# Routing the first batch to expert 0 inside the attention, and a new order of work between attention and the experts

### What does this kernel compute?

```python
# q, k, v (2, 8, 576, 64); f (2, 8, 576); 1152 tokens of 512; all float32
scores = q @ k.T / 8 + decay(f), causal; attn = softmax(scores); x = attn @ v   # -> (1152, 512)
logits = x @ w_gate                       # (1152, 8)
expert_idx = argmax(logits); gate_w = softmax(logits)[expert_idx]
# every expert takes its first 288 tokens, the rest of its tokens are dropped (row stays 0)
h = relu(disp[e] @ w1[e]); y = h @ w2[e]  # 8 experts, 512 -> 1024 -> 512
x = gate_w * y at the kept tokens
h = x @ w_in; g = 0 | (h + 1)**2 / 4 | h  # by h <= -1, between, h >= 1
out = g @ w_out                           # 512 -> 2048 -> 512
```

### What was edited?

The first batch's gate, one-hot rows, places, `sel` and `sx` are worked out inside the attention steps 25 to 39, in buffers of their own. Behind the attention TensorE does the first batch's gathering for two of the four banks where 12 filler matmuls stood, then the counts of both batches, then the other two banks, then the second batch. VectorE makes the second batch's `sel` and low parts ahead of the chain that ends in `dest`; before, the low parts of all ten tiles stood behind it. One weight chunk (6, the first half of the second matrix of the expert that comes second) gets a slot of its own and is cut earlier, and other cuts move to other places in the experts 1 and 2. The transposes of the sorted rows move back by some places inside expert 0. The layout of buffers moves with this. The core of the diff:

```diff
+        LENT = 6
...
-                return (FF if g % 4 < 2 else DM), g % 4
+                return (FF if g % 4 < 2 else DM), (4 if g == LENT else g % 4)
...
+            if g == LENT:
+                eng.wait_ge(x0_ps, KD)
+            elif g == LENT + 4:
+                eng.wait_ge(y_ps, KD)
+            elif g < 4 * E:
...
-        SORT_AT = {(0, 3): [0, 1], (1, 3): [2, 3], (2, 3): [4, 5], (3, 3): [6, 7], (7, 0): [8]}
+        SORT_AT = {(1, 3): [0, 1], (2, 3): [2, 3], (3, 3): [4, 5], (7, 0): [6, 7], (7, 1): [8]}
         Y_AT = 3
+        EARLY = PAIRS // 2 + 1
+        EARLY_SX = [33, 34, 35, 37, 38]
         W2_CUTS = {0: 0, 2: 1, 5: 2, 7: 3}
+        W2_AT = {(e, m): (4 * e + 2 + W2_CUTS[m] // 2, W2_CUTS[m] % 2) for e in range(3, E) for m in W2_CUTS}
+        W2_AT.update({(1, 1): (7, 0), (1, 5): (7, 1), (2, 0): (10, 1), (2, 2): (11, 0), (2, 5): (11, 1)})
...
+            sp.wait_ge(starts_sb, 1)
+            sp.wait_ge(x0_ps, KD)
...
+            pool.wait_ge(x_out, 16 * TILES)
             g.memset(x_t[:, :, N:PADN], 0.0).then_inc(pads, 1)
...
+                        if p == EARLY:
+                            pe.wait_ge(e_onehot, 1)
+                            mm(e_before, tri_b[:], onehot[:, 0:NT, :].rearrange("p t e -> p (t e)"), start=True, stop=False)
+                            for d in range(1, NT):
+                                mm(e_before[:, d * E:], ones_b[:], onehot[:, 0:NT - d, :].rearrange("p t e -> p (t e)"),
+                                   start=False, stop=(d == NT - 1))
...
-            spin(12, 3)
+            def select(i, part, blocks):
+
+                pe.wait_ge(sx_hi if part == 0 else sx_lo, i + 1)
+                if part == 0:
+                    pe.wait_ge(sel_sb, i + 1)
+                for kk in blocks:
+                    last = mm(bank(4 + kk, CAP), sx(i)[:, part, P * kk:P * kk + P], sel(i),
+                              start=(i == 0 and part == 0), stop=(i == TILES - 1 and part == 1))
+                    if i == TILES - 1 and part == 1:
+                        last.then_inc(x0_ps, 1)
+
+            for part in range(2):
+                for i in range(NT):
+                    select(i, part, (0, 1))
...
-            spin(4, 3)
...
+                for i in range(NT):
+                    select(i, part, (2, 3))
+            for part in range(2):
+                for i in range(NT, TILES):
+                    select(i, part, range(KD))
...
+            def select_hi(i, gate):
+                act.wait_ge(gates, i // NT + 1)
+                A.activation(sx(i)[:, 0].rearrange("p (h d) -> p h d", h=HEADS), rows(i), ACT.Copy,
+                             scale=gate[:, i:i + 1]).then_inc(sx_hi, 1)
...
+                if n == NT * EARLY + 3:
+                    act.wait_ge(e_steps, 3)
+                    A.activation(e_expo, e_shifted, ACT.Exp).then_inc(e_exp, 1)
+                if n in EARLY_SX:
+                    select_hi(EARLY_SX.index(n), e_gate)
...
-            act.wait_ge(gates, 1)
-            for i in range(TILES):
-                select_hi(i)
+            for i in range(NT, TILES):
+                select_hi(i, small[:, 5, :])
             for i in range(TILES):
                 scaled_rows(i)
             act.wait_ge(xr_a, TILES)
...
+                    cut_hi(LENT, 0)
+                    cut_hi(LENT, 1)
...
+                    cut_hi(LENT + 4, 0)
...
+            def compare(i, place):
+                V.tensor_scalar(sel(i), slot_f[:], place[:, i:i + 1], None, ALU.is_equal).then_inc(sel_sb, 1)
...
+            def select_lo(i, gate):
+                dve.wait_ge(sx_hi, i + 1)
+                V.scalar_tensor_tensor(out=sx(i)[:, 1].rearrange("p (h d) -> p h d", h=HEADS), in0=rows(i),
+                                       scalar=gate[:, i:i + 1],
+                                       in1=sx(i)[:, 0].bitcast(F32).rearrange("p (h d) -> p h d", h=HEADS),
+                                       op0=ALU.mult, op1=ALU.subtract).then_inc(sx_lo, 1)
...
+            def route_early(n):
+
+                logits, pick = lg[:, 0:NT, :], e_pick9[:, :, 0:E]
+                at = n - NT * EARLY
+
+                def spread(a):
+                    return a.unsqueeze(2).to_broadcast([P, NT, E])
+
+                if at == 0:
+                    V.memset(e_pick9[:, :, E:E + 1], 0.5)
+                    dve.wait_ge(xl_sb, HEADS)
+                    V.tensor_reduce(logits, xl[:, 0:HEADS, :, D:XC].rearrange("p h t e -> p t e h"), AX_X, ALU.add
+                                    ).then_inc(r_first, 1)
+                    dve.wait_ge(r_first, 1)
+                    early(V.reduce_max(e_best, logits, AX_X))
+                if at == 1:
+                    early(V.tensor_tensor(pick, logits, spread(e_best), ALU.is_equal))
+                    early(V.tensor_tensor(e_tiles(e_shifted), logits, spread(e_best), ALU.subtract))
+                if at == 2:
+                    early(V.tensor_tensor(pick, pick, erank[:, 0:NT, :], ALU.mult))
+                    early(V.reduce_max(e_pmax, e_pick9, AX_X))
+                    V.tensor_tensor(onehot[:, 0:NT, :], pick, spread(e_pmax), ALU.is_equal).then_inc(e_onehot, 1)
+                    dve.wait_ge(e_onehot, 1)
+                    early(V.tensor_scalar(e_off, onehot[:, 0:NT, 0], -4096.0, 4096.0, ALU.mult, ALU.add))
+                if at == 5:
+                    dve.wait_ge(e_exp, 1)
+                    early(V.reduce_sum(e_total, e_tiles(e_expo), AX_X))
+                    early(V.tensor_scalar(e_total, e_total, 1.0e-9, None, ALU.add))
+                    V.reciprocal(e_gate, e_total).then_inc(gates, 1)
+                if at == 7:
+                    for i in range(NT):
+                        compare(i, e_place)
+                if n - 1 in EARLY_SX:
+                    select_lo(EARLY_SX.index(n - 1), e_gate)
...
+                    if p == EARLY:
+                        dve.wait_ge(ox_ps, 2 * p)
+                        early(V.tensor_tensor(e_place, e_tiles(e_before)[:, :, 0], e_off, ALU.add))
...
-            for i in range(TILES):
-                compare(i)
+            for i in range(NT, TILES):
+                compare(i, place0)
+            for i in range(NT, TILES):
+                select_lo(i, gate)
...
-            def select_lo(i):
-                dve.wait_ge(sx_hi, i + 1)
...
-            for i in range(TILES):
-                select_lo(i)
```

More of the change, by code:

```diff
@@ L106, in program @@
         pt2 = sb("pt2", [P, 2, NT, G2], F32, att)
-        spare = sb("spare", [P, 7424], F32, att)
+        sx_a = sb("sx_a", [P, NT, 2, DM], F32R, att)
+        sel_a = sb("sel_a", [P, NT, CAP], F32R, att)
+        pre = sb("pre", [P, 864], F32, att)
         q_nat = sb("q_nat", [P, 2, NT, P], F32, att)
@@ L133, in program @@
         route = ExitStack()
+        small = sb("small", [P, 16, TILES * E], F32, route)
+        sel_b = sb("sel_b", [P, NT, CAP], F32R, route)
+        sb("under_a", [P, 9184], F32, route)
+        sx_b = sb("sx_b", [P, NT, 2, DM], F32R, route)
         xr = sb("xr", [P, TILES, XW], F32, route)
-        small = sb("small", [P, 16, TILES * E], F32, route)
-        sx = sb("sx", [P, TILES, 2, DM], F32R, route)
-        sel = sb("sel", [P, TILES, CAP], F32R, route)
         route.close()
@@ L192, in program @@
         gates, places0 = sem("gates"), sem("places0")
+        e_steps, e_exp, e_onehot = sem("e_steps"), sem("e_exp"), sem("e_onehot")
         sel_sb, sx_hi, sx_lo = sem("sel_sb"), sem("sx_hi"), sem("sx_lo")
@@ L273, in slot_free @@
                 return
-            if g < 4 * E:
+            if g == LENT:
[3 more added lines that the diff above has]
+            elif g < 4 * E:
                 e, c = divmod(g, 4)
@@ L331, in program, with sx, sel, e_tiles @@
         block = ctx.enter_context(nc.Block())
+        def sx(i):
+            return sx_a[:, i] if i < NT else sx_b[:, i - NT]
+        def sel(i):
+            return sel_a[:, i] if i < NT else sel_b[:, i - NT]
+        e_shifted, e_expo = pre[:, 0:NT * E], pre[:, NT * E:2 * NT * E]
+        e_pick9 = pre[:, 2 * NT * E:NT * (3 * E + 1)].rearrange("p (t e) -> p t e", t=NT)
+        e_best, e_pmax, e_total, e_gate, e_off, e_place = (pre[:, NT * (3 * E + 1 + j):NT * (3 * E + 2 + j)] for j in range(6))
+        e_before = bank(7, NT * E, 2 * 2 * XC)
+        def e_tiles(a):
+            return a.rearrange("p (t e) -> p t e", t=NT)
         def window(start, r):
@@ L703, in _ @@
             last.then_inc(r_ps, 1)
-            spin(4, 3)
[L706 to L715, removed]
             pe.wait_ge(xl_sb, BH)
             for part in range(2):
-                for i in range(TILES):
-                    select(i, part)
+                for i in range(NT):
[3 more added lines that the diff above has]
+                    select(i, part, range(KD))
             def sorted_t(t):
@@ L769, in expert @@
                         wait_cut(pe, 4 * e + 3)
-                    s, c = slots[2 + kk // 4], DM * (kk % 4) + P * m
```

(46 more changed lines are left out.)

### Where does the old version spend its time?

How to read it: one execution, slowest core, us unless ns; L and a number is a source line. 1 busy time by engine, 2 the same in 40 slices (tenths; PEclk the granted TensorE clock), 3 DMA queues, 4 the chain that set the end, 5 groups by cost and what they waited for, 6 DMA issues and landing times. The chain is left out here.

```text
span 537.3 us, 8995 instructions
## 1 busy us (share of the span) xinstructions
PE 523.8 (97%) x3366; PEld 455.3 (85%) x3366; DVE 317.5 (59%) x655; ACT 286.1 (53%) x579; POOL 35.0 (7%) x53
## 2 busy tenths in 40 slices
PE   8999999999999999999999999999999999999994
PEld 4566666667899898999999999899999999999993
DVE  4556666769655988965657574866434443354341
ACT  4777777747545686654636373656333333333340
POOL 5000000000712000000000000000002000020002
PEclk9999999999999999999999999999999999999998
DMA  5977763100785556556262722543001000010001
GB/s 116 250 181 213 208 210 116 24 1 1 245 293 210 190 202 236 181 213 234 79 235 80 236 78 80 157 118 117 0 2 59 2 0 1 0 60 1 0 2 59
DMA packets 51100, 63.01 MB, mean 117 GB/s; under 512 B 30512, under 2 KB 30544, under 8 KB 51056
## 3 DMA queue, kind: packets, MB, share of 16 engines
q1 hardware_dynamic: 48448, 57.38, 34.0%
q0 software_dynamic: 1520, 4.75, 2.4%
q10 hardware_dynamic: 1088, 0.30, 0.3%
HBM read 57.65 MB, written 4.77 MB: 116 GB/s over the span
## 5 line engine op out<-in xcount | busy, mean ns | idle before, releaser
L298 DVE TENSOR_TENSOR slot<-stage,slot 128x1024 fp32r<-128x1024 f32 x80 | 95.7, 1220 | 14.9 <-ACT slot L291 14.8
L1022 ACT ACTIVATE act_t<-ps,half 128x384 f32<-128x384 f32 x48 | 27.9, 581 | 109.0 <-PE ps L802 109.0
L291 ACT ACTIVATE slot<-stage 128x1024 fp32r<-128x1024 f32 x80 | 81.9, 1054 | 2.7 <-DMA stage<-in_moe_w_out_dram 1.8
L1379 DVE SCALAR_TENSOR_TENSOR act_t<-act_t 128x384 f32<-128x384 f32 x48 | 26.8, 559 | 91.2 <-ACT act_t L1022 91.2
L800 PE MATMUL ps<-y_t,slot 128*128 128x384 f32 x192 | 64.8, 338 | 0.0
L802 PE MATMUL ps<-y_t,slot 128*128 128x384 f32 x192 | 64.6, 336 | 0.0
L801 PE MATMUL ps<-y_t,slot 128*128 128x384 f32 x192 | 64.4, 336 | 0.0
L811 PE MATMUL ps<-slot,g_t 128*128 128x512 f32 x144 | 56.7, 394 | 0.7 <-DVE g_t L1372 0.7
L812 PE MATMUL ps<-slot,g_t 128*128 128x512 f32 x144 | 56.6, 393 | 0.0
L813 PE MATMUL ps<-slot,g_t 128*128 128x512 f32 x144 | 56.0, 389 | 0.0
L983 ACT ACTIVATE hid<-ps 128x288 fp32r<-128x288 f32 (+3 forms) x64 | 24.6, 384 | 54.1 <-PE ps L742 53.8
(11 more groups left out here) (193 smaller groups left out, 1076.5 us busy)
## 6 DMA issues: line engine op xcount, KB each, us to landing
stage<-in_moe_w_dram SPq DMA_DIRECT2D x32, 1024.0 KB, 5.6
cb<-c_scratch SPq DMA_DIRECT2D x7, 576.0 KB, 4.7
stage<-in_moe_w_in_dram SPq DMA_DIRECT2D x6, 512.0 KB, 3.8
stage<-in_moe_w_out_dram SPq DMA_DIRECT2D x6, 512.0 KB, 3.7
x_sorted<-x_scratch SPq DMA_DIRECT2D x9, 258.0 KB, 4.2
q_nat<-in_q_dram SPq DMA_DIRECT2D x16, 128.0 KB, 2.6
v_nat<-in_v_dram SPq DMA_DIRECT2D x16, 128.0 KB, 2.5
cb<-c_scratch SPq DMA_DIRECT2D x14, 144.0 KB, 5.0
```

The lines of the kernel that those rows point to most:

```text
L291: nc.scalar.activation(s[:, 0, at], stages[n_buf][:, at], ACT.Copy).then_inc(w_hi, 1)
L298: nc.vector.tensor_tensor(s[:, 1, at], stages[stage_of(g)[0]][:, at], s[:, 0, at].bitcast(F32), ALU.subtract).then_inc(w_lo, 1)
```

### What were the times without the change?

| what | value |
|---|---|
| median of 3 runs | 539.16 us (539.11 to 539.22) |
| profiled execution | 539.12 us, its span 537.3 us |
| granted TensorE clock, mean over the span | 0.997 of full speed |
| busy: TensorE, VectorE, ScalarE | 523.8, 317.5, 286.1 us |
| of the 24 us from 90 to 114 (last attention steps): TensorE, VectorE, ScalarE busy | 23.76, 17.16, 17.18 us |
| expert 0's first product starts | 139.54 us |

### What did the forecast say?

The prediction took the later of TensorE's gathering and ScalarE's copies behind the scaled rows to set expert 0's start; 1.1 + 1.5 + 0.7 - 0.9 = +2.4 us gave 541.5 us, range 539.2 to 543.6.

### What happened to the run time?

About level: a run takes 0.43% more time than it did.

The changed kernel takes 541.95 us as the median of 5 runs (540.96 to 542.11) against 539.19 us (539.11 to 539.23), a ratio of 1.0043 with a 95% interval of 1.0033 to 1.0054: 2.8 us slower by the medians. The profiled execution took 541.59 us with a span of 539.8 us; the mean granted clock over the span fell from 0.997 to 0.992.

A forecast was written before the change was run, and what follows sets the result against it.

The forecast's parts named there:

- a sum of +2.4 us: Whole kernel: 1.1 + 1.5 + 0.7 - 0.9 us, slower than before, giving 541.5 us.
- The direction: Whole kernel: predicted slower by over 0.2%, with a chance of 0.74.
- the mechanism: Between attention and expert 0: ScalarE's scaled rows wait for VectorE's longer chain, so expert 0 starts 1.1 us later.
- the four terms: Whole kernel: late expert 0 +1.1 us, slower clock +1.5, extra attention work +0.7, earlier weight chunks -0.9.
- The delay of expert 0 by the chain: Before expert 0: chain behind five comparisons and five low parts ends at 133.2 instead of 131.24; 1.1 us lost.
- the gathering would be shorter and bring nothing: Behind the attention: TensorE done near 132.4 instead of 138.8 us, yet expert 0 waits for ScalarE until about 140.65.
- TensorE's idle time: Before expert 0: TensorE was to stand idle for some 8 us.
- predicted loss 1.5 us: First products behind the idle stretch: slower if the granted clock falls, 0 to 2.5 us, likeliest 1.5.
- The attention was predicted to lose 0.7 us: Attention: some 7 us extra on VectorE and 3.5 on ScalarE, both about 70% busy, add 0.7 us.
- The earlier weight cuts: Experts, between 180 and 190 us: earlier chunks and cuts take back most of TensorE's 1.17 us standstill, 0.9 us.

### Why was the prediction right?

The prediction was 541.5 us by a sum of +2.4 us; measured was 541.95 us, +2.8 us. The direction and the mechanism held. Two of the four terms were mis-sized, by 0.5 and 0.8 us in opposite directions, so that the sum came as near as it did is partly luck.

The main cause: behind the attention, expert 0 waits for ScalarE, whose copies into the expert's input stand behind ten scaled rows, and these wait for VectorE's chain to the destinations. The change put five low parts ahead of that chain. With this one thing undone the kernel took 538.68 us against 541.95 for the whole change, 0.9984 of the 539.44 us that the kernel before took beside it (interval 0.9974 to 0.9993), and the stretch from the attention's end to expert 0 fell from 20.37 to 17.09 us. So the rest of the change had made that stretch 2.2 us shorter than the 19.32 us of the kernel before; the order on VectorE took 3.3 us.

- The delay of expert 0 by the chain was predicted as 1.1 us and measured as 1.05 us (19.32 to 20.37). That the gathering would be shorter and bring nothing was right: it was over at 134.3 us, and expert 0 began only at 142.10.
- TensorE's idle time was predicted as some 8 us, measured 7.79. The granted clock fell to its lower level in it; predicted loss 1.5 us, measured 1.6 us (expert 0 took 31.13 instead of 29.52 us). With filler matmuls in the idle time it took 29.52 us at full clock, and the kernel 539.61 us, 1.0006 of the kernel before. The Trainium skill (TensorE: Matmul & The Clock Gate, Part 1: The HAM clock gate) says that idleness puts this clock to 1.2 GHz and activity brings it back to 2.4; the rows agree: 0.50 late in the idle time and for about the first 3.5 us of expert 0, 1.00 behind that.
- The attention was predicted to lose 0.7 us and lost 1.19 (99.84 to 101.03 us). This term was mis-sized by averaging: VectorE was about 70% busy, but a low part of 0.74 us stood right ahead of maxima of the scores for which TensorE waits, and its wait there grew from 0.22 to 0.88 us. With the first batch's low parts in later steps the attention took 100.37 us. By the start times of the same matmuls in the two traces, 0.22 us of the other 0.53 us arise at TensorE's five extra products for the places, at 87 us, and 0.32 us in two later steps; no run took these apart, and their cause stays open.
- The earlier weight cuts were predicted to give back 0.9 us and gave 1.67 (160.72 to 159.05 us for the experts 1 to 7). The estimate counted most of TensorE's two stops between 180 and 190 us (1.17 us of idle time) and nothing else. Both went whole, and counted from one matmul's start to the next they had cost 1.27 us; a third, at 201.7 us, went too and was worth 0.32 us. The fourth, at 207 us, stayed. With the cuts at their old places the three came back, the stage took 160.74 us and the kernel 543.08 us.

By the two traces 1.05 + 1.61 + 1.19 - 1.67 = 2.18 us; 0.32 us more comes from the first 20 us of the span, in which both kernels do the same work (more on it at the end), and together they are the 2.5 us between the spans (537.3 and 539.8).

### What carries over to other kernels?

When one engine works for two others that the next stage waits for, find which of the two ends last, and put what that one needs first in the engine's list. Here VectorE worked for the gathering on TensorE and for the scaled rows on ScalarE: counted from the end of the attention, the gathering could end 1.3 us later at no cost, while a chain that ended 3.3 us earlier brought expert 0 forward by 3.3 us. Shortening work on an engine that was only just the last one creates idle time on it, and on TensorE this idle time had a second price, 1.5 to 2.2 us for the slower first products behind it; fillers in the idle time cost nothing there. Work moved into a stretch where an engine is 70% busy was not free: it cost 0.66 us less where it did not stand in front of what another engine waits for.

### What did the runs show of the hardware?

The clock's price differs from run to run of nearly the same program. TensorE's idle time was 7.79 us both in the changed kernel and with the first batch's low parts moved to later places in the attention, but the clock fell between 138 and 140 us in one trace and between 136 and 138 in the other, came back near 146 and near 147 us, and cost 1.6 and 2.2 us. With the low parts later, the six measured times show the same: 540.36 to 540.49 us in the three executions with a mean granted clock of 0.992, 541.98 to 542.23 us in the three with 0.986 to 0.987. With the second batch's low parts back behind the chain, TensorE idled 3.2 us, and the clock fell only after TensorE had begun to work again (products of 288 columns started 0.13 us apart at 139.32 and 0.24 us apart from 139.45 on) and cost 1.5 us all the same (expert 0 took 31.02 us, 29.52 at full clock).

The start is not constant either: the 14 fillers with which every version begins took 5.16 us in the trace of the kernel before and 5.47 us in that of the changed kernel, and 6.15 us in the longest of the others:

```profile
1.07 5.16 PE L525 MATMUL ps<-ones_b 128*128 128x512 bf16 x14 [1.07 <-DVE ones_b L1039]
```

```profile
1.07 5.47 PE L555 MATMUL ps<-ones_b 128*128 128x512 bf16 x14 [1.07 <-DVE ones_b L1087]
```

The fillers are the same; what differs is for how long they run slowly. They start 0.43 us apart at first and 0.22 us apart later, the same halving as in expert 0 where the granted clock rises (0.24 to 0.13 us). In the kernel before this change comes near 5.2 us, in the changed kernel near 5.7, and in the longest of the others all 14 stand 0.43 us apart. The clock column of the windows reads 1.00 there, so it does not show it. All that follows shifts with it (20.38, 20.70 and 21.36 us for the same maximum), so a difference of a few tenths between two single executions of this kernel says nothing about a change.
